# Layer inputs turned in three pieces, the last attention tile mixed into step 0, weights shared by both batches around the second layer

## The edit

- Steps: only the last two blocks f of the last expert and the first two of the second layer run batch by batch, in pairs: (f, 0), (f+1, 0), (f, 1), (f+1, 1). Each weight is loaded and split once, 40 in all; both weights of a pair lie in the two slots.
- The turn of x into operands is cut into three pieces with places of their own in the plan: turn and copy to x_raw; sums (DVE) and first high parts (ACT); the other high parts. The low parts are made from x_raw, by POOL ahead of the first layer and partly by DVE ahead of the second. The scratch bank is given back after the two copies.
- The logits are computed the other way round: w_gate is the stationary operand, 256 tokens are the moving one, and two small transposes follow.
- What is left of the last attention tile is spread through step 0 by another schedule, and four of step 0's six D run at the end of step 0 and not in step 1.
- The sums of a weight (sum_up) are a piece of their own, one step ahead of the splits.
- scale_first (the first expert's output times its gate) is cut into single tiles between the D.
- Weight 1 and the hidden parts of step 1 wait for pool_x in place of the last turned x.

```diff
     for x in range(NX):
-        if x in (NE - 1, NE):
-            steps += [(x, f, b) for b in range(B) for f in range(FQ)]
-        else:
-            steps += [(x, f, b) for f in range(FQ) for b in range(B)]
+        for f in range(0, FQ, 2):
+            if (x, f) in ((NE - 1, FQ - 2), (NE, 0)):
+                steps += [(x, g, b) for b in range(B) for g in (f, f + 1)]
+            else:
+                steps += [(x, g, b) for g in (f, f + 1) for b in range(B)]
     STEPS = len(steps)
     wid, wids, last_step = [], [], {}
     for n, (x, f, b) in enumerate(steps):
-        if not wids or wids[-1] != (x, f):
+        if (x, f) not in wids:
             wids.append((x, f))
-        wid.append(len(wids) - 1)
-        last_step[len(wids) - 1] = n
+        wid.append(wids.index((x, f)))
+        last_step[wid[n]] = n
...
+    def turned_x(layer, b, i):
+        pair = (layer, b, i)
+        pieces = [(("turn_x", *pair),), (("sum_x", *pair), ("hi_x", *pair, 0)), (("hi_x", *pair, 1),)]
+        if not layer:
+            pieces[2:2] = [(("logits", b, i),)]
+            pieces.append((("turn_logits", b, i),))
+        return pieces
...
                     if g == NG - 1 and j == 2:
-                        order += ends
+                        if later:
+                            order.append(later.pop(0))
+                        if ends:
+                            order.append(ends[0])
+                            later = ends[1:]
                         ends = []
+                    elif later:
+                        order.append(later.pop(0))
                     take = (2, 0, HG * 2)[j]
                     order += pending[:take]
                     pending = pending[take:]
-                if g == NG - 1:
-                    order += late
-                    late = []
                 if g and T:
                     order.append((("load_sinks", T),))
                 far = i >= 2
@@ -115,14 +129,15 @@
                 if g == NG - 1:
                     pending.append((("normalise", T), ("load_v", T + 2)) if T >= 1 else (("normalise", T),))
                     if i >= HALF:
-                        ends = [(("turn_x", 0, b, i - HALF),)]
-                        late = [(("logits", b, i - HALF),)]
+                        ends = turned_x(0, b, i - HALF)
+        order.insert(30, (("sum_up", 0),))
         for j in range(4):
             order.insert(40 + 5 * j, (("split_up", 0, j),))
         for j in range(2):
             order.insert(60 + 5 * j, (("split_dn", 0, j),))
         order.insert(70, (("load_up", 1), ("load_dn", 1)))
-        return order, pending + ends + late
+        order.insert(80, (("sum_up", 1),))
+        return order, pending + later + ends
...
+        second = []
         for n, (x, f, b) in enumerate(steps):
-            work = []
-            if n == 1:
-                work += [("split_up", 1, j) for j in range(4)] + [("load_up", 2)]
-                work += [("split_dn", 1, j) for j in range(2)] + [("load_dn", 2)]
-            if n and last_step[wid[n - 1]] == n - 1 and wid[n - 1] + 2 < NW:
-                w = wid[n - 1] + 2
-                work += [("split_up", w, j) for j in range(4)] + [("load_up", w + 1)]
-            if n >= 2 and last_step[wid[n - 2]] == n - 2 and wid[n - 2] + 2 < NW:
-                w = wid[n - 2] + 2
-                work += [("split_dn", w, j) for j in range(2)] + [("load_dn", w + 1)]
+            work, scale = [], []
+            for w in range(1, NW):
+                if n == (last_step[w - 2] + 1 if w > 1 else 1):
+                    work += [("split_up", w, j) for j in range(4)] + [("load_up", w + 1)]
+            for w in range(1, NW):
+                if n == (last_step[w - 2] + 2 if w > 1 else 1):
+                    work += [("split_dn", w, j) for j in range(2)] + [("load_dn", w + 1)]
+            work += [("sum_up", w) for w in range(2, NW) if last_step[w - 2] == n]
             if n >= 2:
                 x0, f0, b0 = steps[n - 2]
                 if x0 == 0 and f0 == FQ - 1:
-                    plan.append(("scale_first", b0))
-                if x0 == NE - 1 and f0 == FQ - 1:
-                    pieces += [(("turn_x", 1, b0, i),) for i in range(HALF)]
+                    scale = [("scale_first", b0 * QT + t) for t in TILES]
             def fill():
                 if work:
                     plan.append(work.pop(0))
             def tile(t):
-                if n:
+                if n > 1:
                     plan.append(("D", n - 1, t))
+                if scale:
+                    plan.append(scale.pop(0))
             def spot(main):
-                for _ in range(2):
+                for _ in range(2 if len(second) > 5 else 1):
+                    if second:
+                        plan.extend(second.pop(0))
+                if main and n and pieces:
+                    plan.extend(pieces.pop(0))
+            def tail(k):
+                for _ in range(k if n == 0 else 0):
                     if rest:
                         plan.extend(rest.pop(0))
-                if main and n and pieces:
-                    plan.extend(pieces.pop(0))
+            if x == NE and f == 0:
+                while second:
+                    plan.extend(second.pop(0))
             plan.append(("P", n, 1))
             fill()
+            tail(2)
             spot(True)
             plan.append(("P", n, 5))
             fill()
             tile(0)
+            tail(1)
             spot(False)
             plan.append(("P", n, 2))
             fill()
             tile(1)
             plan.append(("parts", n, 0))
+            tail(1)
             spot(True)
             plan.append(("P", n, 6))
             fill()
             tile(2)
+            tail(1)
+            if n == 1:
+                plan.append(("D", 0, 4))
             plan.append(("P", n, 7))
+            tail(2)
             spot(False)
             tile(3)
             plan.append(("parts", n, 3))
@@ -196,10 +225,20 @@
             fill()
             tile(4)
             plan.append(("parts", n, 1))
+            if n and steps[n - 1][0:2] == (NE - 1, FQ - 1):
+                for i in range(HALF):
+                    second += turned_x(1, steps[n - 1][2], i)
             spot(True)
+            if n == 1:
+                plan.append(("D", 0, 5))
             plan.append(("P", n, 4))
             tile(5)
             plan.append(("parts", n, 2))
+            if n == 0:
+                for t in range(4):
+                    tail(2 if t == 1 else 1)
+                    plan.append(("D", 0, t))
+                tail(len(rest))
             spot(False)
             plan.extend(work)
...
+                for c in range(NC):
+                    ins = raw.matmul(dst[0:NE, 0:2 * P], wg[:, c, :], x_raw[:, :, c, :], start=(c == 0), stop=(c == NC - 1))
+                ins.then_inc(pe_lg, 1)
+            def turn_logits(b, i):
+                dst = scratch_for(("turn_logits", b, i))
+                e.wait_ge(dve_lg, x_n(0, b, i))
                 for s in range(2):
-                    for c in range(NC):
-                        ins = raw.matmul(dst[:, s * NE:(s + 1) * NE], x_raw[:, s, c, :], wg[:, c, :],
-                                         start=(c == 0), stop=(c == NC - 1))
-                ins.then_inc(pe_lg, 1)
+                    ins = raw.transpose(dst[:, s * NE:(s + 1) * NE], logitT[:, s * P:(s + 1) * P], ident[0:NE, 0:NE])
+                ins.then_inc(pe_lt, 1)
...
+                for s, name in enumerate(("turn_x", "turn_x2")):
+                    raw.activation(x_raw[:, s, :, :], blocks(scratch[name, layer, b, i]), ACT.Copy).then_inc(act_x, 1)
+            def hi_x(layer, b, i, late):
+                pair = x_n(layer, b, i) - 1
+                cut = slice(i * P, (i + 1) * P)
                 if layer:
                     e.wait_ge(pe_p, p_n(last_up[NE - 1, b], 4))
-                raw.activation(x_raw[:, 0, :, :], one, ACT.Copy).then_inc(act_x, 1)
-                raw.activation(x_raw[:, 1, :, :], two, ACT.Copy).then_inc(act_x, 1)
-                raw.activation(x_hi[b][:, 0:2, :, cut].rearrange("p a c t -> p (a c) t"), one, ACT.Copy).then_inc(act_x, 1)
-                raw.activation(x_hi[b][:, 2, :, cut], two[:, 2:4, :], ACT.Copy).then_inc(act_x, 1)
-                for j in range(2):
-                    e.wait_ge(dve_sum, X_SUM * pair + 2 * j + 2)
-                    raw.activation(x_hi[b][:, 3 + 2 * j:5 + 2 * j, :, cut], x_sum[:, 2 * j:2 * j + 2, :, :],
-                                   ACT.Copy).then_inc(act_x, 1)
+                if late:
+                    e.wait_ge(dve_sum, X_SUM * (pair + 1))
+                    for j in range(2):
+                        raw.activation(x_hi[b][:, 3 + 2 * j:5 + 2 * j, :, cut], x_sum[:, 2 * j:2 * j + 2, :, :],
+                                       ACT.Copy).then_inc(act_x, 1)
+                    return
+                e.wait_ge(act_x, X_ACT * pair + 2)
```

(126 more changed lines are left out.)

27 lines of the change are left out of this document (11 added, 16 removed).

## What the kernel has to compute

```python
# attention: q, k, v are (2, 8, 768, 64); 4 sinks, window 128
scores = q @ k.T / sqrt(64);  keep = (pos < n_sink) | (0 <= rel < window)
x = softmax(where(keep, scores, -1e9)) @ v          # then heads to columns: x is (1536, 512)
# first layer: w1 (8, 512, 1024), w2 (8, 1024, 512)
G = exp(x @ w_gate - max)                           # (1536, 8), then 8 rounds of:
G /= G.sum(1) + 1e-9;  G /= G.sum(0) + 1e-9;  G *= 1536 / 8
y = sum over e of G[:, e] * (maximum(x @ w1[e], 0) @ w2[e])
# second layer: w_in (512, 2048), w_out (2048, 512)
out = maximum(y @ w_in, 0) ** 2 @ w_out
```

## The kernel as it stood

| | before |
|---|---|
| median of 3 runs | 1509.38 us (1507.47 to 1511.29) |
| profiled execution | 1511.47 us, span 1509.7 us |
| TensorE busy (PE) | 1439.3 us, 95% |
| weight loads (PEld) | 1269.8 us, 84% |
| VectorE / ScalarE / GpSimd busy | 801.8 / 546.0 / 563.5 us |
| granted TensorE clock, mean | 0.975 |
| chain that ended last | PE 85%, ACT 4%, DVE 4%, issue 3%, POOL 3% |
| loads of up weights / down weights | 48 / 48, 512 KB each |

### One profiled run, no edit

How to read it: one execution, slowest core, us unless ns; L and a number is a source line. 1 busy time by engine, 2 the same in 40 slices (tenths; PEclk the granted TensorE clock), 3 DMA queues, 4 the chain that set the end, 5 groups by cost and what they waited for, 6 DMA issues and landing times.

```text
span 1509.7 us, 19583 instructions
## 1 busy us (share of the span) xinstructions
PE 1439.3 (95%) x7315; PEld 1269.8 (84%) x7315; DVE 801.8 (53%) x1529; ACT 546.0 (36%) x1208; POOL 563.5 (37%) x559
## 2 busy tenths in 40 slices
PE   6989889999999999999999999999999988888999
PEld 5777778988898988888889898988888877777887
DVE  5556336645545545454555545545456654555665
ACT  3555344223233333333233332333344444443231
POOL 2421134265233242332323333233456565554310
PEclk9979789999999999999999999999999999999999
DMA  4323001001001010110101001110021111221102
GB/s 108 91 44 70 1 14 57 28 29 37 34 28 43 28 43 29 30 41 29 42 29 38 33 28 43 28 42 29 28 71 56 56 56 42 61 66 46 38 1 84
DMA packets 78998, 64.34 MB, mean 43 GB/s; under 512 B 40496, under 2 KB 65072, under 8 KB 78896
## 3 DMA queue, kind: packets, MB, share of 16 engines
q1 hardware_dynamic: 78896, 63.01, 14.2%
HBM read 59.85 MB, written 3.15 MB: 42 GB/s over the span
## 4 chain that ended last, share of the span: by engine, by line
PE 85%; ACT 4%; DVE 4%; issue 3%; POOL 3%; DVEq 0%; POOLq 0%; ACTq 0%
PE bank L679 42%; PE bank L658 36%; PE bank L595 2%; PE bank L568 1%; POOL dn_lo L1261 1%; PE bank L623 1%; ACT prob L869 1%; PE bank L577 1%; PE bank L603 1%; PE bank L543 1%; DVE acc L1040 1%; POOL acc L1268 1%; ACT hid_hi L852 0%; DVE part L1021 0%; ACT x_raw L787 0%
## 5 line engine op out<-in xcount | busy, mean ns | idle before, releaser
L1037 DVE SCALAR_TENSOR_TENSOR acc<-bank,gate,acc 128x512 f32<-128x512 f32 x336 | 251.9, 750 | 372.3 <-PE bank L679 372.2
L679 PE MATMUL bank<-dn_hi,hid_hi 128*128 128x512 f32 x960 | 376.4, 392 | 20.7 <-POOL dn_lo L1261 20.5
L658 PE MATMUL bank<-x_hi,up_hi 128*128 128x384 f32 x1120 | 381.2, 340 | 12.2 <-ACT part L829 12.1
L679 PE MATMUL bank<-dn_hi,hid_lo 128*128 128x512 f32 x960 | 382.9, 399 | 0.0
L679 PE MATMUL bank<-dn_lo,hid_hi 128*128 128x512 f32 x960 | 381.0, 397 | 0.0
L658 PE MATMUL bank<-x_lo,up_hi 128*128 128x384 f32 x1120 | 380.3, 340 | 0.0
L658 PE MATMUL bank<-x_hi,up_lo 128*128 128x384 f32 x1120 | 377.6, 337 | 0.0
L1261 POOL TENSOR_TENSOR dn_lo<-dn_raw,dn_hi 128x512 fp32r<-128x512 f32 x96 | 122.8, 1291 | 337.7 <-ACT dn_hi L819 337.7
L658 PEld LDWEIGHTS bank<-x_hi,up_hi 128*128 128x128 f32 x1120 | 213.2, 190 | 37.6 <-ACT part L829 18.0
L844 ACT ACTIVATE hid_hi<-part 128x384 fp32r<-128x384 f32 x192 | 100.8, 525 | 378.4 <-DVE part L1005 378.4
L658 PEld LDWEIGHTS bank<-x_lo,up_hi 128*128 128x128 f32 x1120 | 213.1, 190 | 21.4
(11 more groups left out here) (114 smaller groups left out, 1225.6 us busy)
## 6 DMA issues: line engine op xcount, KB each, us to landing
up_raw<-in_moe_w SPq DMA_DIRECT2D x36, 512.0 KB, 3.4
dn_raw<-in_moe_w SPq DMA_DIRECT2D x36, 512.0 KB, 3.6
up_raw<-in_moe_w_in SPq DMA_DIRECT2D x12, 512.0 KB, 3.6
dn_raw<-in_moe_w_out SPq DMA_DIRECT2D x12, 512.0 KB, 3.6
q_raw<-in_q SPq DMA_DIRECT2D x12, 256.0 KB, 4.1
k_raw<-in_k SPq DMA_DIRECT2D x12, 256.0 KB, 3.1
v_t<-in_v SPq DMA_DIRECT2D x12, 256.0 KB, 3.3
out<-acc SPq DMA_DIRECT2D x12, 256.0 KB, 2.0
```

The costliest lines, as they stand in the source:

```text
L658: i = raw.matmul(dst[:, 0:N], w[:, a, c, :], moving[:, m, c, :], start=(first and c == 0 and p == 0), stop=(c == 1 and p == 2), skip_group ...
L679: ins = raw.matmul(bank[D_BANKS[d % 2]][:, :], hid[:, 2 * j + half, cut], w[:, j, :], start=(j == 0 and p == 0), stop=(j == 1 and p == 2))
L1037: raw.scalar_tensor_tensor(acc[:, T, :], src, gate[:, T, x:x + 1], acc[:, T, :], ALU.mult, ALU.add).then_inc(dve_y, 1)
```

## Forecast, written ahead of the run

TensorE was taken to bound the kernel, with gains only where it falls behind its plain rate: 26 (second layer) + 8 (logits) + 6 (psT wait) + 3 (scaling) = 43 off 1509.4, so 1466 us, range 1449 to 1488.

## Measured

Faster: a run takes 2.6% less time than it did.

| | before | after |
|---|---|---|
| median | 1510.34 us (1507.47 to 1517.33, 4 runs) | 1472.97 us (1470.64 to 1474.24, 4 runs) |
| after / before | | 0.9744, 95% interval 0.9708 to 0.9781 |
| span of the profiled execution | 1509.7 us | 1468.8 us |
| PE / POOL busy | 1439.3 / 563.5 us | 1417.6 / 497.2 us |
| granted clock, mean | 0.975 | 0.986 |

The change takes off 37.4 us, 2.5%. In the new kernel L709 is the up-product (L658 before), L730 the down-product (L679), L646 the sink product (L603) and L665 the logits (L623).

What follows compares the result with a forecast made beforehand.

Steps and rivals of the forecast that it cites:

- Second layer: Passage from the last expert to the second layer: 26 us back of 38.6 lost, 30.2 of them idle.
- two reasons: Second layer: eight weight preparations taken away, and the turn of x no longer on ScalarE and VectorE in one lump.
- a few stalls: Second layer: stalls of up to 3.8 us stay at the four remaining weights with one step's notice.
- 228.4 us plus 12.6: Second layer: 1142 matmuls at 0.2 us are 228.4 us; 12.6 is what stays of the 38.6 lost after 26 back.
- Attention: Attention: 14 us back, 8 from the logits and 6 from the sink product's wait for psT.
- The wait of the sink product for psT: Attention: 12.4 us of waiting, put down to ScalarE held by the turn of x; half, 6 us, back.
- The logits: Attention: old logits cost 19.2 us busy and 3.2 idle, the new form 14.4, so 8 us back.
- 4 products at 0.48 us: Attention: each new logits takes four 256-column products, at most 0.48 us each by the sink product of that width.
- First expert's scaling: At 320 to 340 us, while GpSimd scaled the first layer in one run: 3.8 us lost, 3 back.
- The way to the other side: Attention tail in step 0: twelve pieces wait some 3 us each, 36 in all, attention gains nothing: 1516 us; slower 0.05.

## Review

### Why the forecast held, and which of its terms were off

The forecast was 1466 us, in a range of 1449 to 1488, and the kernel took 1473. The forecast took 43 us off, the measurement 37.4. Two terms were too large and one too small; that the sum came so near is in part luck.

**The main cause.** Two parts of the change carry the outcome. The first is that both batches use a weight around the second layer before it is replaced, so that 40 weights are prepared and not 48: with the old order of steps put back alone the kernel took 1495.4 us, 22.4 more, and 19.4 of these lie in the stretch around the second layer. The second is the turn of x ahead of the first layer, cut into pieces: with all its copies and sums in one lump, at one spot of the plan, the kernel took 1485.1 us, 12.1 more, and with the lump and the logits in the old form 1492.8, 19.9 more. 19.4 and 19.9 together are 39.3, some 2 us over the measured 37.4; the medians are known to some 5 us either way, and both parts undone at once weren't tried.

**Second layer: 26 us forecast, 17.6 in the traces. The size was off, and half of the reason.** I named two reasons, fewer weights and the turn of x no longer in one lump. Only the first counts: with the turn there in a lump the kernel took 1472.7 us, no more than with the pieces. TensorE waited 20.5 us for the low parts of down weights (dn_lo) before and 7.3 after, and 26.6 again with the old order. The step that failed is that a few stalls would be all that stayed: I priced the stretch at 228.4 us plus 12.6, and it takes 249.4. 18.0 us of idle time are left, spread over dn_lo (7.3), the hidden parts that ScalarE copies (3.4), the low parts of x (3.3), VectorE's sums (1.0) and a wait that the trace gives no engine for (3.0).

The mechanism is one of order, not of busy engines. GpSimd was busy for 153 of 267 us there before. But with the old order put back, the second half of dn_hi (the high parts, from which dn_lo is made) stands in ScalarE's order behind hidden parts that wait for VectorE's squares, and dn_lo stands behind that. In the new kernel the longest wait that is left, 5.5 us, comes the same way, with the turn of x in the row: dn_hi stands behind four copies of the turn on ScalarE, dn_lo behind two low parts of x on GpSimd, and the down-product begins when dn_lo is done (start, length, operation):

```profile
1204.83 1.13 ACT L850 ACTIVATE x_hi<-x_sum 128x512 fp32r<-128x512 f32 x2
1205.87 1.06 ACT L840 ACTIVATE x_raw<-bank 128x512 f32<-128x512 f32 x2
1206.82 0.63 ACT L881 ACTIVATE dn_hi<-dn_raw 128x512 fp32r<-128x512 f32 x1
1205.52 2.49 POOL L1345 TENSOR_TENSOR x_lo<-x_sum,x_hi 128x512 fp32r<-128x512 f32 x2 [6.94 <-ACT x_hi L850]
1207.96 1.27 POOL L1355 TENSOR_TENSOR dn_lo<-dn_raw,dn_hi 128x512 fp32r<-128x512 f32 x1
1209.29 0.80 PE L730 MATMUL bank<-dn_hi,hid_hi 128*128 128x512 f32 x1 [5.51 <-POOL dn_lo L1355]
```

That GpSimd's part is long bears on it: in the kernel before, one dn_lo of 128x512 takes 1291 ns, where VectorE's add of the same size takes 688. The Trainium skill's GPSIMD Engine Reference, section "When to use GPSIMD", calls GpSimd some two times slower for elementwise work on two inputs; the trace agrees, 1.9 times, though that VectorE add reads one input from PSUM.

**Attention: 14 us forecast, 19.5 in the traces. One term was too small, and one was read wrongly.** The wait of the sink product for psT (the turned sink probabilities), 12.4 us, was rightly put down to ScalarE: psT stood behind six copies and a wait for sums, and now stands behind two. I gave it 6 us; with the lump alone put back the kernel took 12.1 more, with 17.4 us of that wait. The logits, on the other hand, got 8 us for their new form, and that step failed. The profile before gave 19.2 us for 96 records of old products, or 3.6 for most pairs of tiles, and I took that for their cost. It was their cost at 1.2 GHz: at 2.4 GHz the old form takes 1.95 us and the new one 1.89. With the old form alone put back the 96 records took 11.5 us, where the new form takes 11.4, and the kernel took 1473.3, 0.3 more. The forecast for the new form itself, 4 products at 0.48 us, came out (1.89 us for the four), but by luck: 0.48 was the mean length of one record of the sink product, and a product has two records, which overlap.

The 19.5 us are one execution of each kernel. 4.6 of them were there before the first turn of x: a group of products with v that began at 46.9 us before began at 42.3 after, but at 47.2 with the old logits put back, and up to there that kernel has the plan of the new one. By the medians, 37.4 less the 17.6 and 4.1 us of the other two places, some 16 us are left for attention, an estimate that the 14 of the forecast doesn't miss by more than the medians are known to.

**The clock explains part of the rest.** With lump and old logits put back, TensorE stood idle for 4.3 and for 4.2 us behind psT, and the granted clock was 0.50 (1.2 GHz) from 68 to 76 and from 90 to 108 us, behind these waits. Over three tiles of attention it is 0.92 with the pieces, 0.86 with the lump alone and 0.73 with lump and old logits, and nearly the same work keeps TensorE busy for 39.3, 41.3 and 47.8 us. So there a wait of 4 us cost more than 4. But the clock is not the lump's alone: with the old logits alone put back it was 0.71 over these tiles in the slowest execution, without any wait for psT, and it had fallen by 56 us, with the first logits at 79. The Trainium skill's TensorE: Matmul & The Clock Gate, section "Part 1: The HAM clock gate", says that the half clock is the state at rest and that activity lifts it. The traces agree on the two levels, with 3.58 us at 0.50 against 1.95 at 1.00 for the same 16 matmuls. That activity lifts the clock they don't bear out in every stretch: with the old order of steps put back, TensorE was busy for all of 52 to 66 us at 0.50. How much the old logits add behind a lump isn't settled: 1492.8 with both, 1485.1 with the lump alone, in intervals that overlap.

**First expert's scaling: 3 us forecast, 4.1 in the traces.** The two steps around it went from 35.37 to 31.28 us, which is two plain steps, and TensorE's idle time there went from 2.3 us to none. That is read from the traces; the part wasn't undone alone.

**The way to the other side didn't come.** I feared that the attention tail, spread through step 0, would stall TensorE for 36 us. From the first up-product to the start of step 3 the kernel took 59.8 us before (179.7 to 239.5) and 60.2 after (159.9 to 220.1). The old schedule put back alone took 1477.4, 4.4 more, with an interval that overlaps the new kernel's.

### What to carry to other kernels

When engines work in a fixed order, price the place of an instruction in that order, not how busy its engine is: six copies ahead of one small copy cost some 12 us here, and cutting the same lump ahead of the second layer gave nothing, as the waits only moved to other places. Before a group of matmuls is called dear, look at the granted clock of its stretch, since the old form, measured at half the clock (3.58 us), made a new one that costs the same at the full clock (1.95 and 1.89) look nearly twice as good. Where a weight must be prepared on short notice, using it for all its readers before it leaves takes the work away; the rearranged preparation alone, with the old order of steps, left that stretch as long as it was (268.8 us against 267.0).

### What the runs showed of the hardware beyond that

For a float32 product of 8 by 256 outputs over 512 terms it made no difference, at a granted clock of 1.00, which operand was stationary: 16 short matmuls (128x8) took 1.95 us, 8 long ones (128x256) 1.89.

The clock differs between executions of the same instructions. Up to step 3 and beyond, the kernel with the old order of steps has the plan of the new kernel, yet step 3 began at 225.6 us against 220.1, and from 51 to 75 us the granted clock was 0.65 against 0.88 (first the new kernel, then that one):

```profile
51.00:75.00 24.00, 23.02 (x149) 17.31 (x149) 13.19 (x46) 11.38 (x36) 8.33 (x12) 0.88 0.33 83
```

```profile
51.00:75.00 24.00, 24.00 (x122) 19.43 (x123) 8.80 (x31) 9.10 (x30) 5.93 (x8) 0.65 0.31 83
```

There TensorE was busy all the time and passed 122 matmuls where it had passed 149. With the old logits put back, the profiled execution was 11.2 us behind at a point up to which its plan is the new kernel's too. Differences of that size in the attention part of a single trace are therefore no evidence of anything in the kernel.
